# An attention stage with two mixture layers: another order of the loading queue, and finer counts of its copies

### What is the reference?

```python
q_bits = (np.einsum('bhsd,dk->bhsk', q, proj) > 0)      # 2 x 8 heads, 768 tokens, 64 wide, 6 bits
k_bits = (np.einsum('bhsd,dk->bhsk', k, proj) > 0)
mask = q_bucket[:, :, :, None] == k_bucket[:, :, None, :]
scores = scale * np.matmul(q, k.transpose(0, 1, 3, 2))
scores = np.where(mask, scores, -1000000000.0)
attn = np.exp(scores - np.max(scores, axis=-1, keepdims=True))
attn = attn / (np.sum(attn, axis=-1, keepdims=True) + 1e-09)
out = np.matmul(attn, v)
...
x = moe(x=x, w_in, w_out)          # h = x @ w_in; g = h * sigmoid(1.702 h); g @ w_out
return moe2(x=x, w_gate, w_noise, noise, w1, w2)
```

### Which lines change?

The loading program of the attention loop is put in another order, and two counting semaphores become five. The store of a pair's row sums and its reading back move ahead of the operand copies of head a. The next pair's load of K moves from behind the copies of head b to a place ahead of the masks of head a. The counts asm_a and asm_b, which held operand copies and mask copies together, become asm_a, asm_bq and asm_bk for the copies, and masks_a_in and masks_b_in for the masks; the copies of head b are reordered so that those from Q come first. Each waiting engine waits on the counts that it needs.

```diff
--- before.py
+++ after.py
@@ -277,7 +277,10 @@
         pair_high = sem("pair_high")
         pair_low = sem("pair_low")
         asm_a = sem("asm_a")
-        asm_b = sem("asm_b")
+        asm_bq = sem("asm_bq")
+        asm_bk = sem("asm_bk")
+        masks_a_in = sem("masks_a_in")
+        masks_b_in = sem("masks_b_in")
         s_ready = sem("s_ready")
         max_ready = sem("max_ready")
         e_ready = sem("e_ready")
@@ -415,8 +418,7 @@
                 sp.dma_start(QF[:, :], qt[p]).then_inc(q_loaded, 16)
 
             def load_k(p):
-                at_least(sp, asm_a, 128 * p)
-                at_least(sp, asm_b, 128 * p)
+                at_least(sp, k_low, p)
                 at_least(sp, pair_scaled, p - 2)
                 sp.dma_start(KF[:, :], kt[p]).then_inc(k_loaded, 16)
 
@@ -450,26 +452,32 @@
 
             def masks_a(p):
                 sp.wait_ge(bits_ready, 2 * (p + 1))
-                place(QB[0], SHARE, BITS, mask_rows(0, 0), asm_a)
+                place(QB[0], SHARE, BITS, mask_rows(0, 0), masks_a_in)
                 sp.wait_ge(keys_ready, 2 * (p + 1))
-                place(KB[0], SHARE, BITS, mask_rows(0, 1), asm_a)
-
-            def all_b(p):
+                place(KB[0], SHARE, BITS, mask_rows(0, 1), masks_a_in)
+
+            def parts_b(p):
                 at_least(sp, s_ready, 2 * QT * p)
-                place(QA[1], C, QHI, C, asm_b)
-                place(QA[1], A, QLO, C, asm_b)
-                place(KA[1], C, KLO, C, asm_b)
-                place(KA[1], A, KHI, C, asm_b)
-                place(QB[1], A, QHI, C, asm_b)
-                place(KB[1], A, KHI, C, asm_b)
-                place(QB[1], SHARE, BITS, mask_rows(1, 0), asm_b)
-                place(KB[1], SHARE, BITS, mask_rows(1, 1), asm_b)
-
-            def spread_sums(p):
+                place(QA[1], C, QHI, C, asm_bq)
+                place(QB[1], A, QHI, C, asm_bq)
+                place(QA[1], A, QLO, C, asm_bq)
+                place(KA[1], C, KLO, C, asm_bk)
+                place(KA[1], A, KHI, C, asm_bk)
+                place(KB[1], A, KHI, C, asm_bk)
+
+            def masks_b(p):
+                place(QB[1], SHARE, BITS, mask_rows(1, 0), masks_b_in)
+                place(KB[1], SHARE, BITS, mask_rows(1, 1), masks_b_in)
+
+            def store_sums(p):
 
                 sp.wait_ge(sums_turned, p + 1)
                 sp.dma_start(sums[p], TURNED[0:2 * QT, :]).then_inc(sums_stored, 16)
+
+            def load_sums(p):
+
                 sp.wait_ge(sums_stored, 16 * (p + 1))
+                at_least(sp, k_low, min(p + 3, PAIRS))
                 for n, rows in enumerate((A, C)):
                     sp.dma_start(RSP[rows, :].rearrange("p (a b) -> p a b", b=P),
                                  sums[p:p + 1, n * QT:(n + 1) * QT, :].to_broadcast([D, QT, P])).then_inc(sums_loaded, 16)
@@ -491,23 +499,26 @@
             load_v(0)
             load_chunk(0, 0, w_in[:, 0:F], w_out, 0, 0)
             for p in range(PAIRS):
+                if p >= 2:
+                    store_sums(p - 2)
+                    load_sums(p - 2)
                 parts_a(p)
-                if p >= 2:
-                    spread_sums(p - 2)
                 if p:
                     load_v(p)
                 if p + 1 < PAIRS:
                     load_q(p + 1)
+                    load_k(p + 1)
                 masks_a(p)
-                all_b(p)
-                if p + 1 < PAIRS:
-                    load_k(p + 1)
+                parts_b(p)
+                masks_b(p)
                 if p % 2 == 0 and p // 2 + 1 < CPE:
                     load_chunk(0, p // 2 + 1, w_in[:, 0:F], w_out, 0, 0)
 
-            spread_sums(PAIRS - 2)
-            sp.wait_ge(asm_a, 128 * PAIRS)
-            sp.wait_ge(asm_b, 128 * PAIRS)
+            store_sums(PAIRS - 2)
+            load_sums(PAIRS - 2)
+            sp.wait_ge(asm_a, 96 * PAIRS)
+            sp.wait_ge(asm_bq, 48 * PAIRS)
+            sp.wait_ge(asm_bk, 48 * PAIRS)
             sp.wait_ge(s_ready, UNITS - QT)
             for n in range(CPE):
                 if n == CPP:
@@ -566,13 +577,14 @@
 
                 pool.wait_ge(q_loaded, 16 * (p + 1))
                 pool.tensor_scalar(QF[:, :], QF[:, :], SCALE, 1.0, ALU.mult, ALU.mult).then_inc(q_scaled, 1)
-                pool.wait_ge(asm_a, 128 * p)
-                pool.wait_ge(asm_b, 128 * p)
+                pool.wait_ge(asm_a, 96 * p)
+                pool.wait_ge(asm_bq, 48 * p)
                 pool.wait_ge(q_scaled, p + 1)
                 high(QHI[:, :], QF[:, :], [S], q_high)
                 pool.wait_ge(q_high, p + 1)
                 pool.tensor_tensor(QLO[:, :], QF[:, :], QHI[:, :].bitcast(F32), ALU.subtract).then_inc(q_low, 1)
                 pool.wait_ge(k_loaded, 16 * (p + 1))
+                pool.wait_ge(asm_bk, 48 * p)
                 high(KHI[:, :], KF[:, :], [S], k_high)
                 pool.wait_ge(k_high, p + 1)
                 pool.tensor_tensor(KLO[:, :], KF[:, :], KHI[:, :].bitcast(F32), ALU.subtract).then_inc(k_low, 1)
@@ -885,8 +897,8 @@
             def bits(m, bank):
 
                 dve.wait_ge(bits_psum, m + 1)
-                at_least(dve, asm_a, 128 * (m // 2))
-                at_least(dve, asm_b, 128 * (m // 2))
+                at_least(dve, masks_a_in, 32 * (m // 2))
+                at_least(dve, masks_b_in, 32 * (m // 2))
                 dve.tensor_scalar(BITS[0:ROWS, half_cols(m % 2)], bank[0:ROWS, 0:HALF], 0.0, OTHER[0:ROWS, :],
                                   ALU.is_gt, ALU.subtract).then_inc(bits_ready, 1)
 
@@ -1236,7 +1248,12 @@
                 h, j = divmod(u, QT)
                 n = h % 2
                 if j == 0:
-                    pe.wait_ge(asm_b if n else asm_a, 128 * (h // 2 + 1))
+                    if n:
+                        pe.wait_ge(asm_bq, 48 * (h // 2 + 1))
+                        pe.wait_ge(asm_bk, 48 * (h // 2 + 1))
+                    else:
+                        pe.wait_ge(asm_a, 96 * (h // 2 + 1))
+                    pe.wait_ge(masks_b_in if n else masks_a_in, 32 * (h // 2 + 1))
                 at_least(pe, e_ready, u - 1)
                 at = slice(j * P, (j + 1) * P)
                 for s in range(2):
```

### What does the profiler show before the change?

One profiled execution on the slowest core, in us unless ns is written; L12 is line 12 of the kernel. 1 busy time (PEld: TensorE's weight loads), 2 busy tenths in 40 slices (PEclk: granted clock), 3 DMA queues, 4 the chain that ended last, 5 costly groups with the idle time before them and its releaser, 6 DMA issues.

```text
span 974.9 us, 14460 instructions
## 1 busy us (share of the span) xinstructions
PE 904.9 (93%) x4928; PEld 776.6 (80%) x4928; DVE 411.0 (42%) x687; ACT 344.7 (35%) x639; POOL 520.8 (53%) x259
## 2 busy tenths in 40 slices
PE   3998999979999999999999729999999999999995
PEld 2997989979988887778777628888888888888884
DVE  3897989969832232222222474222222222222221
ACT  1886878868821221112111302222222222222220
POOL 1658476673486000000019139897939398894654
PEclk8998999989999999999999859999999999999999
DMA  8555665535571010001031421472313145141593
GB/s 211 155 122 156 163 154 163 130 104 137 191 275 62 0 39 6 1 1 43 2 116 57 162 97 55 146 287 70 147 67 150 63 154 194 59 169 44 163 237 55
DMA packets 47624, 112.24 MB, mean 115 GB/s; under 512 B 6325, under 2 KB 6409, under 8 KB 47562
## 3 DMA queue, kind: packets, MB, share of 16 engines
q1 hardware_dynamic: 35338, 85.66, 28.7%
q0 software_dynamic: 6176, 14.43, 6.1%
q10 hardware_dynamic: 6048, 11.27, 3.1%
HBM read 68.69 MB, written 24.42 MB: 96 GB/s over the span
## 4 chain that ended last, share of the span: by engine, by line
PE 79%; DMA 5%; DVE 5%; SPq 4%; POOL 2%; ACT 2%; issue 1%; POOLq 0%; ACTq 0%; DVEq 0%
PE H L1496 6%; PE H L1498 6%; PE Y L1517 6%; PE H L1497 6%; PE Y L1519 6%; PE Y L1518 6%; PE HP L1346 5%; PE HP L1348 4%; PE HP L1347 4%; PE O L1269 4%; PE PT L1255 4%; PE YP L1366 4%; PE YP L1367 4%; PE YP L1368 4%; SPq L430 4%; DMA KB<-BITS 4%
## 5 line engine op out<-in xcount | busy, mean ns | idle before, releaser
L563 POOL TENSOR_TENSOR W<-RAW,NIL 128x2048 fp32r<-128x2048 f32 (+1 forms) x44 | 144.8, 3291 | 243.5 <-DMA RAW<-in_w_dram 243.4
L615 POOL TENSOR_TENSOR W<-RAW,W 128x2048 fp32r<-128x2048 f32 (+1 forms) x44 | 184.9, 4202 | 3.5
L985 DVE TENSOR_TENSOR HP<-HP,SG 128x512 f32<-128x512 f32 x48 | 33.6, 699 | 166.7 <-ACT SG L791 166.7
L900 DVE TENSOR_TENSOR PLO<-PT,PHI 128x512 fp32r<-128x512 f32 x144 | 98.2, 686 | 10.6 <-ACT PHI L749 8.2
L1496 PE MATMUL H<-W,TXH 128*128 x248 | 99.9, 403 | 1.8 <-DVE TXL L1173 1.8
L1517 PE MATMUL Y<-W,THH 128*128 x248 | 99.4, 401 | 2.0 <-DVE THL L1179 2.0
L749 ACT ACTIVATE PHI<-PT 128x512 fp32r<-128x512 f32 x144 | 85.9, 597 | 38.3 <-PE PT L1255 36.5
L895 DVE TENSOR_REDUCE NMX<-SP 128x1 f32<-128x768 f32 x96 | 90.4, 942 | 20.8 <-PE SP L1245 20.8
L858 ACT ACTIVATE THH<-TH 128x512 fp32r<-128x512 f32 x62 | 33.7, 596 | 180.0 <-DVE STG L1184 161.5
L1498 PE MATMUL H<-W,TXL 128*128 x248 | 97.2, 392 | 0.0
L1497 PE MATMUL H<-W,TXH 128*128 x248 | 97.2, 392 | 0.0
(11 more groups left out here) (218 smaller groups left out, 1827.9 us busy)
## 6 DMA issues: line engine op xcount, KB each, us to landing
RAW<-in_w_dram SPq DMA_DIRECT2D x32, 1024.0 KB, 9.6
result_slots<-ZERO SPq DMA_DIRECT2D x1, 7936.0 KB
result_slots<-STG ACTq DMA_DIRECT2D x31, 256.0 KB, 2.8
RAW<-in_w_in_dram SPq DMA_DIRECT2D x4, 1024.0 KB, 8.0
RAW<-in_w_out_dram SPq DMA_DIRECT2D x4, 1024.0 KB, 6.7
QF<-in_qt_dram SPq DMA_DIRECT2D x8, 384.0 KB, 5.4
KF<-in_kt_dram SPq DMA_DIRECT2D x8, 384.0 KB, 3.1
VF<-in_vt_dram SPq DMA_DIRECT2D x8, 384.0 KB, 5.0
```

Of the source, the lines that this page charges most:

```text
L563: pool.tensor_tensor(out, src, nil.to_broadcast(shape), ALU.add).then_inc(done, 1)
L615: pool.tensor_tensor(W[:, bass.ds(part + WPART + off, size)], RAW[slot * 2 + which][:, bass.ds(off, size)], W[:, bass.ds(part + off, size) ...
```

### What were the times without the change?

| what | before |
|---|---|
| median of 3 runs | 972.62 us (968.2 to 973.31) |
| profiled execution, its own time | 976.65 us |
| its span | 974.9 us |
| PE busy | 904.9 us (93%) |
| POOL busy | 520.8 us (53%) |
| DVE busy (VectorE) | 411.0 us (42%) |
| ACT busy (ScalarE) | 344.7 us (35%) |
| mean granted TensorE clock | 0.97 of full speed |

### What was predicted before the run?

The prediction took TensorE to bound the attention stage, waiting after the start on head a's mask copies. It summed 972.6 - 10.2 (waits) - 4 (clock) + 1.5 (K load) = 959.9 us, predicting 960.0, range 953.0 to 970.0.

### What happened to the run time?

The kernel now needs 1.3% more time.

The changed kernel takes 982.75 us (median of four runs, 980.47 to 986.33), the kernel before 970.41 us in the same comparison: a ratio of 1.0129, with a 95% interval of 1.0081 to 1.0176. It is slower by about 12 us.

A forecast was written before the change was run, and what follows sets the result against it.

The forecast's parts named there:

- Finer counts let the split of Q start about 3 us earlier: Attention loop: the split of Q waits only for its own readers, issued before head b's masks, about 3 us earlier.
- the 10.2 us of waits: TensorE's waits for head a's mask copy in three of seven pairs, 10.2 us in all, expected to go nearly whole.
- The store's 3.31 us: Row sums' store held the queue 3.31 us before the masks; moved before the operand copies, where the queue was idle.
- The K load ahead of the masks costs 1.5 us: K's load, now ahead of the masks, can delay the first pair's opening scores; estimated at 1.5 us.
- the rival: K loads crowd mask copies in every pair: three stalls stay, five other pairs gain 3.1 us each; 988 us, chance 0.07.
- The two steps: Earlier split of Q and moved store of row sums, off the masks' path: over 6 us against an average 3.4 us wait.
- About 4 us of granted clock: Of 6.8 us of speed lost in stretches with or after a stall, perhaps 4 us return with steady work.
- The three stretches: Attention stretches that hold or follow a stall, granted clock 0.93, 0.97 and 0.96: 3.6 + 1.4 + 1.8 = 6.8 us lost.

### Why was the prediction wrong?

The forecast was 960.0 us, faster with a chance of 0.78; measured were 982.75 us against 970.41. The main cause of the measured outcome is that the masks of head a now land later than TensorE needs them in five pairs where three were late before (16.7 us of waits instead of 10.2), because the two moves put something in front of them: the load of K, and the wait for the turned row sums. With both moves undone and only the finer counts and the order of head b's copies left, the kernel took 963.96 us, with no such wait at all behind the start. So the counts gained 0.86% and the two moves cost 2.2%, by the ratios 0.9914 and 1.0129. In the profiled executions PE idled 76.7 us with the whole change and 62.5 us with the counts alone: 14.2 of the 15.1 us between their spans.

Point by point:

- *Finer counts let the split of Q start about 3 us earlier, and the 10.2 us of waits go nearly whole.* Right, and shown by the counts alone: none of the three waits was left, and 963.96 us lies near the 960 that was forecast for everything. The split started 3.0 us after the issue of head b's last mask copy before (118.67 and 115.66), and 0.1 us ahead of it with the counts alone (110.58 and 110.68).
- *The store's 3.31 us come off the path, since it falls to a time at which the queue was idle.* This is a step that failed. The queue was idle, but the data were not there. In the trace before, the operand copies of the fourth pair leave at 95.58 us, and VectorE writes the turned sums only at 97.95 us; the two rows of the timeline of the kernel before are

```profile
95.58 0.53 SPq L430 DMA_DIRECT2D QA<-QHI  x1
```

```profile
97.95 0.27 DVE L920 COPY TURNED<-PR 12x128 f32<-12x128 f32 x1
```

so a store ahead of the copies had to hold them by more than 2 us. After the change the queue waited there for 84.8 us in seven times, and the operand copies of that pair left at 98.75, where with the counts alone they left at 90.63. Of these 8.1 us, 2.6 are delay that the changed kernel already had (its sums were turned at 95.60, against 93.00); the rest is the hold by the store. With the store freed from that wait in five of the seven rounds (it then stores another pair's sums), and all else as in the change, the kernel took 972.46 us, 10.3 us less. Nor was there anything to gain: with the counts alone the store stayed behind the copies and held the queue for 3.25 us (94.96 to 98.21), and no masks were late. The Trainium skill's page "DMA: Bandwidth & Descriptors", in its section "Anatomy of one DMA", which is written for transfers that GpSimd issues, says of the DMA engines in general that any semaphore wait happens on the issuing sequencer before dispatch. The trace agrees for the sync engine's queue: no transfer left it during these waits.
- *The K load ahead of the masks costs 1.5 us, in the first pair only.* This failed too. For the first pair the size was right: about 1.4 us (7.6 us of wait, 6.2 with K put back). For the later pairs the forecast put the cost at nothing and gave no reason. The way in which it costs time stood in the forecast as the rival, 988 us with K crowding the masks in every pair, with a chance of 0.07. It did come in the later pairs: with the K load put back behind the copies of head b, 4.9 of their 16.7 us of waits were left, and the kernel took 967.56 us, 15.2 us less. In the change, K landed at 111.56 us and the first scores behind the masks ran at 112.19. With only a quarter of K's bytes in the same place the kernel took 976.34 us. The section "Queues, rings and completion order" of the same page of the Trainium skill says that each DMA engine consumes descriptors in ring order, and also that a later one may finish its write before an earlier one. The trace agrees with the order as far as it goes, with scores 0.63 us behind K; no run shows the landing of the masks by itself.
- *The two steps add up to over 6 us per pair against 3.4 us of shortage.* Beyond the first pair the sum counted what was taken off the path and nothing that came onto it. PE's work for a pair left almost no slack: around the fourth pair it ran out at 109.54 us, and the masks were late by 2.65 us. Two delays of a few us each, in series ahead of the same landing, were enough, and it took both: the second pair, with K ahead of its masks but no store yet, and the last pair, with the store but neither Q nor K to load, were not late. As they delay the same landing, taking either away takes back more than half of the loss, and taking both away 18.2 us, not the 25.5 of the sum.
- *About 4 us of granted clock come back.* Open. The three stretches that held 0.93, 0.97 and 0.96 before had 1.00, 1.00 and 0.96 after, although the waits were longer; and the stretch from 112 to 160 us, which the forecast left out, had 1.00 before in spite of a wait of 1.95 us, and 0.96 after. With the counts alone, and no such waits, all four held 1.00, as the step supposed, but the first 60 us held 0.89, against 0.91 before. Over whole executions the granted clock was 0.970 to 0.980 before, 0.968 to 0.978 after and 0.974 to 0.980 with the counts alone. So the slower time is not the clock's, and no gain from it in the time was shown.

Which of the two moves costs more is not settled: the intervals of the two kernels that take one of them away, 0.9947 to 1.0006 and 0.9986 to 1.0036, overlap. And the 6.7 us by which the idle time grew between the two profiles, which is 8.2 us more for masks and 1.5 less for other things, is less than the 12.3 us between the medians and than the least that the ratio's interval allows (8 us). The profiled execution of before took 976.65 us, 6 us over its median, and held a granted clock of 0.91 in its first 60 us where that of after held 1.00; whether that is all of the difference is open.

### What carries over to other kernels?

Before a transfer with a wait is moved ahead on an in-order queue, look up when its data are written, not when the queue is idle: the queue's idle time is worth nothing if the wait ends after the transfers behind it were due. A bulk load whose data are needed late should stand behind small copies that an engine is waiting for; here 384 KB ahead of two copies of 36 KB cost 15.2 us in a 970 us kernel beside a held store, and 7.9 us without it. And when a change makes several moves, price each by itself: counting what each engine truly waits for, with the copies in the order in which they are needed, gained 0.9%, and the two moves made with it cost more than twice that.

### What did the runs show of the hardware?

A transfer's time to landing here depended on what stood just ahead of it more than on its size: right behind the 384 KB loads of V and Q, K took 6.1 us with 384 KB and 5.5 us with 96 KB; at the end of the round, right behind copies of 36 KB, it took 3.1 us with 384 KB. Likewise the store of the row sums landed in 1.3 us on an empty queue and took 3.31 us behind six copies.

A gap of the same length did not always lower the granted clock. After a wait of 3.59 us in the kernel before, the granted clock was 0.50 (1.2 GHz) from 80.6 to 86.0 us, and the first score matmul took 0.69 us; after one of 3.55 us in the changed kernel, it was 1.00 (2.4 GHz) from 81.4 to 90.0 us, and the matmul took 0.41 us. In the changed kernel it fell behind waits of 2.97 and 4.55 us: 0.50 from 146 to 148 us and 0.53 from 211 to 213. These are the rows of the two timelines, before and after:

```profile
80.65 0.69 PE L1244 MATMUL SP<-KA,QA 128*128 128x384 f32 x1 [3.59 <-DMA KB<-BITS]
```

```profile
81.49 0.41 PE L1261 MATMUL SP<-KA,QA 128*128 128x384 f32 x1 [3.55 <-issue]
```
